# Start of a fused attention and MoE kernel: swapped rows on VectorE, early silu table, weight roundings after silu, softmax of two groups in slot 8

**Trace summary.** How to read it: one execution, slowest core, us unless ns; L and a number is a source line. 1 busy time by engine, 2 the same in 40 slices (tenths; PEclk the granted TensorE clock), 3 DMA queues, 4 the chain that set the end, 5 groups by cost and what they waited for, 6 DMA issues and landing times.

```text
span 1296.5 us, 33445 instructions
## 1 busy us (share of the span) xinstructions
PE 1269.7 (98%) x13467; PEld 1108.8 (86%) x13467; DVE 976.4 (75%) x1403; ACT 642.9 (50%) x1133; POOL 6.6 (1%) x14
## 2 busy tenths in 40 slices
PE   5999999999999999999999999999999999999998
PEld 3888888888888888888888888888888888888887
DVE  7977777777787777777788777887787777777743
ACT  6454555534644446545355454555454455544452
POOL 0000000000000000000000000000000000100000
PEclk9999999999999999999999999999999999999999
DMA  9111010111001110101110011101011100110000
GB/s 304 41 44 44 15 43 32 44 44 45 14 32 44 43 45 14 44 32 44 45 43 14 32 45 44 44 18 40 32 44 44 45 14 32 44 44 13 14 14 13
DMA packets 13562, 53.46 MB, mean 41 GB/s; under 512 B 1376, under 2 KB 4704, under 8 KB 13280
## 3 DMA queue, kind: packets, MB, share of 16 engines
q1 hardware_dynamic: 13408, 51.25, 11.5%
HBM read 38.66 MB, written 12.58 MB: 40 GB/s over the span
## 4 chain that ended last, share of the span: by engine, by line
PE 93%; DVE 1%; issue 1%; ACT 0%; DVEq 0%
PE ps L423 57%; PE ps L477 32%; PE ps L424 3%; DVE hid L765 1%; PE ps L394 1%; ACT silu L610 0%; DVE stat L739 0%; DVE out_sb L724 0%; ACT out_half L600 0%; DVE hid_lo L717 0%; DVE attn_main L697 0%; DVE stat L743 0%; DVE attn_tail L698 0%; DVE stat L741 0%; DVEq L764 0%
## 5 line engine op out<-in xcount | busy, mean ns | idle before, releaser
L610 ACT ACTIVATE silu<-ps 128x512 f32<-128x512 f32 x384 | 229.8, 599 | 608.3 <-PE ps L423 608.2
L765 DVE TENSOR_TENSOR hid<-ps,silu 128x512 f32<-128x512 f32 x384 | 264.7, 689 | 295.8 <-PE ps L424 216.0
L477 PE MATMUL ps<-down_w,hid_hi 64*128 64x384 f32 x3072 | 469.1, 356 | 0.0
L477 PE MATMUL ps<-down_w,hid_lo 64*128 64x192 f32 x3072 | 393.5, 252 | 0.0
L477 PEld LDWEIGHTS ps<-down_w,hid_lo 64*128 64x128 f32 x3072 | 293.4, 187 | 16.1
L477 PEld LDWEIGHTS ps<-down_w,hid_hi 64*128 64x128 f32 x3072 | 289.7, 184 | 12.2
L717 DVE TENSOR_TENSOR hid_lo<-hid,hid_hi 128x512 fp32r<-128x512 f32 x384 | 262.0, 682 | 0.1
L593 ACT CAST hid_hi<-hid 128x512 fp32r<-128x512 f32 x384 | 234.9, 612 | 2.0 <-DVE hid L765 1.9
L686 DVE TENSOR_TENSOR prod<-slab,probs 128x768 f32<-128x768 f32 x192 | 182.8, 953 | 3.9
L423 PE MATMUL ps<-xt_hi,up_hi 64*128 64x512 f32 x384 | 155.4, 405 | 9.7 <-DVE hid L765 8.6
L424 PE MATMUL ps<-xt_hi,up_hi 64*128 64x512 f32 x384 | 155.5, 405 | 0.0
(11 more groups left out here) (86 smaller groups left out, 2656.3 us busy)
## 6 DMA issues: line engine op xcount, KB each, us to landing
slab<-in_x SPq DMA_DIRECT2D x29, 960.0 KB
out<-out_sb SPq DMA_DIRECT2D x32, 384.0 KB, 2.3
probs<-in_weight_gen SPq DMA_DIRECT2D x1, 2912.0 KB, 17.2
slab<-in_x SPq DMA_DIRECT2D x2, 840.0 KB
up_raw<-in_moe_w_gate SPq DMA_DIRECT2D x4, 288.0 KB, 9.9
down_raw<-in_moe_w_out SPq DMA_DIRECT2D x2, 576.0 KB, 7.1
up_raw<-in_moe_w_val SPq DMA_DIRECT2D x4, 192.0 KB, 10.6
slab<-in_x SPq DMA_DIRECT2D x2, 288.0 KB, 4.8
```

Source lines behind the costliest of these rows:

```text
L477: last = nc.tensor.matmul(down_ps[:, t, 0:width], part[rows, t * P:(t + 1) * P], down_w[rows, j, 0:width], start=enters and (j, half) == ( ...
L610: nc.scalar.activation(silu[j % 2][:], gate_ps[bank(par, j)], ACT.Silu).then_inc(silu_done, 1)
L765: nc.vector.tensor_tensor(hid[j % RING][:], value_ps[bank(par, j)], silu[j % 2][:], ALU.mult).then_inc(hid_done, 1)
```

**Timings so far.**

| what | value |
|---|---|
| median of three runs | 1297.28 us (1296.49 to 1297.57) |
| profiled execution, its own time | 1298.25 us |
| span of its profile | 1296.5 us |
| TensorE busy (matmul) | 1269.7 us, 98% |
| VectorE busy | 976.4 us, 75% |
| ScalarE busy | 642.9 us, 50% |
| granted TensorE clock, all 40 slices | 9 (tenths, 9 is 90% or more) |
| VectorE, four softmax instructions of one group (from 4.13 us) | ended at 5.55 us |
| VectorE, the same four for three groups (from 22.33 us) | ended at 25.10 us |
| exchange of 64 x 512 rows: one copy on ScalarE, on VectorE | 0.62 us, 0.42 us |
| VectorE, one conv step of 128 x 768 | 0.95 us |
| TensorE, one slot of `up` and `down` after the first group | about 3.2 us |

**Computes.**

```python
def _attn_ref(x, weight_gen):                      # x [4,4096,192], weight_gen [4,4096,8,7]
    w = weight_gen - np.max(weight_gen, axis=-1, keepdims=True)
    w = np.exp(w)
    w = w / (np.sum(w, axis=-1, keepdims=True) + 1e-09)
    ...
    out = np.einsum('bshk,bskhg->bshg', w, x_unf)  # x_unf: rows s-6 .. s of x, heads split
def _moe_ref(x, w_gate, w_val, w_out):             # 16384 tokens, 192 -> 1536 -> 192
    g = x @ w_gate
    silu = g * (1.0 / (1.0 + np.exp(-g)))
    val = x @ w_val
    return (silu * val @ w_out).astype(np.float32)
```

**Patch.** The exchanged low rows of the first group's x^T are copied on VectorE instead of ScalarE. A one-column silu on ScalarE stands where ScalarE's copies were. `up_high(1)`, `(2)`, `(3)` stand behind silu of slots 0, 2 and 5 instead of before slot 0 and in slots 1 and 4. VectorE finishes the softmax of group 1 alone before the slots and that of groups 2 and 3 in slot 8, behind `split_xt`; the first conv step of group 1 moves from slot 0 to ahead of it.

```diff
-CONV_OF_FIRST = [1, 2, 2, 2, 2, 2, 1, 1, 0, 0, 0, 0]
+CONV_OF_FIRST = [0, 2, 2, 2, 2, 2, 1, 1, 0, 0, 0, 0]
...
+        spare = sb("spare", [P, 1])
...
-                    pe.wait_ge(x_twin, 4 * n + 3)
+                    pe.wait_ge(x_twin, 4 * n + 2)
...
                 if opening:
-                    pe.wait_ge(x_twin, 2)
+                    pe.wait_ge(first_swap, 2)
                 both(up_hi[:, 1, :], swap_lo[par])
                 if opening:
-                    pe.wait_ge(x_twin, 3)
+                    pe.wait_ge(x_twin, 2)
...
             early_exp(1, EARLY - 1, 8)
-            act.wait_ge(xt_split, 1)
-            twin_swap(act, xt_lo[0], swap_lo[0])
+
+            nc.scalar.activation(spare[:], ident[:, 0:1], ACT.Silu)
             act.wait_ge(xt_split, 2)
             nc.scalar.copy(tail_lo[0][UPPER, :], tail_lo[0][LOWER, :]).then_inc(x_twin, 1)
-            up_high(1)
...
-                    if first and j in (1, 4):
-                        up_high(2 + j // 4)
+                    if first and j in (0, 2, 5):
+                        up_high(1 + (j + 1) // 3)
...
+                if isinstance(g, int) and g == 0:
+                    dve.wait_ge(xt_split, 1)
+                    swap_first(xt_lo[0], swap_lo[0])
                 for h in range(2):
                     last = nc.vector.tensor_tensor(tail_columns(tail_lo[par], h), tails[h],
                                                    tail_columns(tail_hi[par], h), ALU.subtract)
...
+            def swap_first(src, dst):
+
+                nc.vector.tensor_copy(dst[UPPER, :], src[LOWER, :])
+                nc.vector.tensor_copy(dst[LOWER, :], src[UPPER, :]).then_inc(first_swap, 1)
...
-                step = 0 if first else sum(CONV_AHEAD)
+                step = 1 if first else sum(CONV_AHEAD)
...
-                        if j == 0 and first:
-
-                            conv_start(1, 1, 0)
...
                     if j == XT_SLOT and not final:
                         split_xt(n + 1, 1 - par)
+                    if first and j == XT_SLOT:
+                        normalise(2, EARLY - 2, 2)
+                        dve.wait_ge(soft_step, steps[0])
...
-            nc.vector.tensor_copy(swap_hi[0][UPPER, :], xt_hi[0][LOWER, :])
-            nc.vector.tensor_copy(swap_hi[0][LOWER, :], xt_hi[0][UPPER, :]).then_inc(first_swap, 1)
+            swap_first(xt_hi[0], swap_hi[0])
             split_xt(0, 0)
-            normalise(1, EARLY - 1, 2)
+            normalise(1, 1, 2)
             dve.wait_ge(soft_step, steps[0])
+            conv_start(1, 1, 0)
+            conv_step(1, 1, 0)
```

**After the run.** New time over old: 1.008, so slower.

The changed kernel takes 1308.09 us (median of six runs, 1307.55 to 1308.60) where the kernel before takes 1297.76 us (six runs): a ratio of 1.008, with a 95% interval of 1.0067 to 1.0093. It is 10.3 us slower. The profiled execution took 1308.46 us, with a span of 1306.7 us.

What follows compares the result with a forecast made beforehand. VectorE was taken to set the first group's pace, with TensorE's last product of slot 8 right behind; its earlier start gave 1297.28 - 2.05, about 1295.2 us, with no charge for the postponed softmax; range 1294.0 to 1296.9 us.

Steps and rivals of the forecast that it cites:

- 1297.28 - 2.05: Whole kernel: the time before less the first group's gain, about 1295.2 us, with nothing charged for the postponed softmax.
- VectorE's earlier start: First group: first hid near 25.7 us, hid of slot 1 near 27.95 instead of 30.00, moving the group about 2.05 us.
- The softmax of groups 2 and 3 put back into slot 8: Slot 8, VectorE: some 2.1 us put back, hid of slot 9 about 1.25 us late, nothing charged because TensorE has room.
- The way to slower that was named: First group: silu table reloaded (1.28 us), softmax holding TensorE 2.1 us; about 1298.6 us; slower by over 0.2% given 0.06.

**Why the prediction was wrong.**

The prediction was 1295.2 us, with a range of 1294.0 to 1296.9; the kernel took 1308.09 us.

- **The main cause of the outcome is not in the order of work.** The change declares a 4-byte tile between the weights and all other tiles, which moves the others by 32 bytes against the weights, and TensorE's products of `up` become slower in all the later groups: 391 to 392 ns instead of 386 to 387 for those with x^T's low parts, a slot 3.325 instead of 3.293 us. The same declaration alone, unused, in the kernel before cost 12.2 us (1310.18 against 1297.96 us). The whole change with that tile allocated last took 1294.59 us (0.9979 of the kernel before), and with the tile ahead of everything, so that the weights move along, the ratio was 0.9979 too.
- **The step that failed** is the sum, "1297.28 - 2.05". It added up what the instructions of the first group would do and put the other 31 groups at no change, because the order of work in them is the old one. In its place the runs showed about 12 us lost in those groups, 0.032 us a slot, from the declaration of the tile: that line has no row in the profile, and the prediction gave it no term.
- **VectorE's earlier start** was sized well. Its first `hid` was forecast near 25.7 us and came at 26.05, the second near 27.95 and came at 28.07, and TensorE's last product of slot 8 started 1.92 us earlier where 2.05 had been forecast. With the tiles back at their distances, the reordering alone took 1294.59 us, which lies inside the predicted range.
- **The softmax of groups 2 and 3 put back into slot 8** cost TensorE nothing that can be seen, as forecast: it took 2.1 us of VectorE's time, `hid` of slot 9 started at 55.16 us, VectorE worked through without a pause, and at 68.18 us it was waiting for TensorE again. TensorE's slots 9 to 11 and the next group's first all began 1.8 to 1.9 us earlier than before.
- **The way to slower that was named**, a second load of silu's table and the postponed softmax holding TensorE by its full 2.1 us, did not happen. Silu's table was loaded once, for 1.28 us from 22.41 us, and no second load stood before the first real silu at 25.12 us.
- The split of the loss: with only the hidden and output tiles displaced the ratio was 1.000 instead of 0.9979, which is 2.7 us. The rest, about 10 us of the 13 between the change and its twin with the tile last, needs the tiles ahead of silu to be displaced too; x^T's are the ones among them that these products read. Displacing x^T by 32 bytes and the hidden tiles by 64, with taps and slabs in place, cost 15.0 us. In slot 3 of the later groups, whose products of `up` follow no product of `down`, x^T displaced by 32 bytes against the weights lengthened the stretch from the first of them to the last from 1.813 to 1.867 us, and displacing the hidden tiles alone left it at 1.813.

**What to carry to other kernels.**

A new tile is a change of its own: when an engine takes about 1% longer for the same instructions with no new wait and the clock as it was, look at which tiles a declaration has moved against each other, and test it with the unused tile alone. Allocate small extra tiles behind everything that TensorE reads, or ahead of all of it, so that the distances between stationary and streamed operands stay; here that turned 1.008 into 0.9979. In this kernel, bound by TensorE in 384 slots, 0.03 us a slot outweighs the 2 us won at the start.

**What the runs showed of the hardware.**

- TensorE's pace depends on the distance between tiles in its memory. Moving the weights and the other tiles together by 32 bytes cost nothing (ratio 0.9979), moving the others alone by 32 bytes cost about 13 us, by 64 bytes 8.9 us. In slot 3 of the later groups, while TensorE alone reads x^T and the weights, the products of `up` took 1.867 us from the first start to the last instead of 1.813 when x^T was displaced by 32 bytes against the weights, wherever the other tiles lay. No other engine touches either there, so it is two reads of TensorE's own that hinder each other. That one is the weight load of a product and the other the stream of a running one is the reading that fits: displacing only the hidden tiles, which `down` loads as its stationary operand, lengthened mainly the product of `up` ahead of `down` (392 instead of 387 ns). This last step was argued, not shown: no run separated the two reads, nor found by which step of bytes they meet. In the kernel before, x^T's tiles start multiples of 512 bytes behind `up_hi` and `up_lo` (the first at byte 157,824, the weights at 44,160 and 62,592); no run moved them by anything but 32 or 64 bytes.
- The Trainium skill, "TensorE: Matmul & The Clock Gate", section "Step-by-step: what each phase is for", says that TensorE has two independent read ports and that "Loading the next tile's weights doesn't steal SBUF read bandwidth from the running matmul." The runs here do not bear that out for every placement: by that sentence the distance between weights and x^T would change nothing, and moving it by 32 bytes took the products with `swap_lo` from 386 to 392 ns.
- The Trainium skill, "SBUF — State Buffer", section "Specifications (TRN2)", gives 16-byte lines. A move by 32 bytes is two whole lines, so the start within a line stays the same, and the loss came all the same; the place within a line is not its cause.
